# The first attention unit in two halves, and the first v tile's products in two parts, in a three-stage attention and gated-MLP kernel

### What does this kernel compute?

```python
# attention: 2 batches, 8 heads, 768 positions, head_dim 64, chunks of 32 queries
for c in range(nc):                      # 8 memory keys + 16 left + 32 own + 8 right
    scores = scale * np.matmul(q_c, k_full.transpose(0, 1, 3, 2))
    a = np.exp(scores - np.max(scores, axis=-1, keepdims=True))
    a = a / (np.sum(a, axis=-1, keepdims=True) + 1e-09)
    out[:, :, c_start:c_end] = np.matmul(a, v_full)
# x: (2, 768, 512)
h = gelu(x @ w_in)                       # d_ff 1024
u, v = h[..., :512], h[..., 512:]
v_n = (v - mu) / np.sqrt(var + 1e-06) * g_ln
v_s = np.einsum('ts,bsd->btd', w_sg, v_n) + b_sg[None, :, None]
x = x + (u * v_s) @ w_out
h = np.maximum(x @ w_in2, 0.0)           # d_ff 1024
conv_out = conv over 3 positions of h
out = (h * sigmoid(conv_out)) @ w_out2
```

### What does the change do?

Unit 0's chain is run per half of head pairs, each half with score, transpose and value banks of its own. The first v tile's eight matmuls with high weights are issued after attend of unit 0, and its four with low weights two units' work later. Warm-up matmuls go from 10 to 7, the others from 32 to 19. Scores(1) uses the ordinary banks. v_win of unit 0 is loaded ahead of the first weight chunks, the low split of chunk 1 goes from GpSimd to VectorE, and chunks 2 to 4's low splits move a unit.

```diff
--- before.py
+++ after.py
@@ -64,9 +64,12 @@
 QK_RING, V_RING, A_RING, M_RING = 2, 2, 2, 4
-WARM_UP, WARM_N = 10, 416
-FILL_FIRST, FILL_SCORES, FILL_TRANSPOSES, FILL_VALUES = 14, 8, 4, 6
-SCORES, SCORES_1, TRANSPOSED, VALUES, F_RING = 4, 2, 0, 6, 3
+WARM_UP, WARM_N = 7, 416
+FILL_FIRST, FILL_VALUES = 16, 3
+SCORES, TRANSPOSED, VALUES, F_RING = 4, 0, 6, 3
+HALF_SCORES, HALF_TRANSPOSED, HALF_VALUES = (4, 2), (0, 1), (6, 2)
 F_ORDER = (("v", 0), ("v", 1), ("v", 2), ("u", 0, 0), ("v", 3), ("u", 0, 1), ("v", 4), ("u", 0, 2),
            ("v", 5), ("u", 0, 3), ("v", 6), ("u", 1, 0), ("v", 7), ("u", 1, 1), ("v", 8), ("u", 1, 2),
@@ -94,7 +97,7 @@
 SPLIT_X = {2: (5,), 3: (7,), 5: (10,), 6: (12,)}
 SPLIT_AT = {j: i for at in (SPLIT_EXP, SPLIT_X) for i in at for j in at[i]}
 LO_AFTER = {i: SPLIT_X.get(i, ()) + SPLIT_EXP.get(i + 1, ()) for i in range(2, NU)}
-LO_AFTER.update({0: (0, 1), 1: (2, 3) + SPLIT_EXP[2]})
+LO_AFTER.update({1: (2, 3), 2: SPLIT_EXP[2] + SPLIT_X[2] + SPLIT_EXP[3]})
 N_RAW = C_SG + 3
 RAW_SLOT = [j if j < C_SG else C_SG + (j - C_SG) % (3 if j < C_O else 2) for j in range(N_CHUNK)]
 RAW_PREV = [max([k for k in range(j) if RAW_SLOT[k] == RAW_SLOT[j]], default=None) for j in range(N_CHUNK)]
@@ -104,7 +107,7 @@
 def load_order():
-    first = [("qk", 0), ("qk", 1), ("chunk", 0), ("chunk", 1), ("v", 0), ("chunk", 2), ("chunk", 3),
+    first = [("qk", 0), ("qk", 1), ("v", 0), ("chunk", 0), ("chunk", 1), ("chunk", 2), ("chunk", 3),
              ("qk", 2), ("v", 1), ("qk", 3), ("chunk", 4), ("chunk", 5)]
     events = []
     for p in range(NU):
...
@@ -329,13 +344,26 @@
             return t[:, :, n * TQ:(n + 1) * TQ].rearrange("p (g r) t -> p g r t", g=2)
-        def scores_bank(n):
-            return SCORES_1 if n == 1 else SCORES
         def scores_at(n):
-            bank = scores_bank(n)
-            return psum[:, bank:bank + 2, 0:NP * KEYS].rearrange("p s (j k) -> p s j k", j=NP)
+            return psum[:, SCORES:SCORES + 2, 0:NP * KEYS].rearrange("p s (j k) -> p s j k", j=NP)
+        def half_scores_at(g):
+            bank, c0 = HALF_SCORES[g], 2 * g * KEYS
+            return psum[:, bank:bank + 2, c0:c0 + 2 * KEYS].rearrange("p s (j k) -> p s j k", j=2)
...
@@ -425,16 +453,12 @@
                 kind, i = F_ORDER[f][:2]
                 if f >= F_RING:
                     pe.wait_ge(free_f, f - F_RING + 1)
-                elif f_bank(f) in (SCORES_1, SCORES_1 + 1):
-                    pe.wait_ge(shifted, 2)
+                else:
+                    pe.wait_ge(x_full, 1)
                 if kind == "v":
-                    def weights_ready(t):
-                        pe.wait_ge(w_lo, C_V + t + 1)
                     pe.wait_ge(x_lo, i + 1)
                     last = product(f_bank(f), P, HALF_FF, lambda h, t: x_r[:, h, t, i * P:(i + 1) * P],
-                                   lambda h, t: wv_r[:, h, t, :], KT, weights_ready if i == 0 else None)
+                                   lambda h, t: wv_r[:, h, t, :], KT)
                 else:
                     d = F_ORDER[f][2]
@@ -456,37 +480,63 @@
-            def scores(n):
-                s, bank = n % QK_RING, scores_bank(n)
-                if n == 2:
-                    pe.wait_ge(shifted, 1)
-                elif n > 2:
-                    pe.wait_ge(shifted, n)
-                if n == 0:
+            def first_v(lows):
+                for t in range(KT):
+                    if lows:
+                        pe.wait_ge(w_lo, C_V + t + 1)
+                    else:
+                        pe.wait_ge(w_hi, C_V + t + 1)
+                        if t < 2:
+                            pe.wait_ge(x_lo_a, 1)
+                        else:
+                            pe.wait_ge(x_lo, 1)
+                    for a in range(1 if lows else 2):
+                        last = nc.tensor.matmul(psum[:, f_bank(0), :], x_r[:, a, t, 0:P], wv_r[:, 1 if lows else 0, t, :],
+                                                start=(not lows and t == 0 and a == 0),
+                                                stop=(lows and t == KT - 1))
+                if lows:
+                    last.then_inc(tile_f, 1)
+            def pair_scores(s, p, bank):
+                at_q = p * (TQ + KEY_COLS)
+                for c in range(NC):
+                    at_k = at_q + TQ + KEY_AT[c]
+                    for e in range(2):
+                        rows = slice(D * e, D * e + D)
+                        last = nc.tensor.matmul(
+                            psum[CHUNK * c:CHUNK * c + CHUNK, bank + e, p * KEYS:(p + 1) * KEYS],
+                            qk_sb[rows, s, at_q + CHUNK * c:at_q + CHUNK * (c + 1)],
+                            qk_sb[rows, s, at_k:at_k + KEYS], start=True, stop=True)
+                return last
+            def half_scores(g):
+                if g == 0:
                     pe.wait_ge(qk_first, 16)
                 else:
-                    pe.wait_ge(qk_in[s], 16 * (n // QK_RING + 1))
+                    pe.wait_ge(qk_in[0], 16)
+                pair_scores(0, 2 * g, HALF_SCORES[g])
+                pair_scores(0, 2 * g + 1, HALF_SCORES[g]).then_inc(scored if g else scored_a, 1)
+            def scores(n):
+                s = n % QK_RING
+                if n == 1:
+                    pe.wait_ge(shifted_a, 1)
+                else:
+                    pe.wait_ge(shifted, n)
+                pe.wait_ge(qk_in[s], 16 * (n // QK_RING + 1))
                 for p in range(NP):
-                    if n == 0 and p == NP // 2:
-                        pe.wait_ge(qk_in[0], 16)
...
+                    last = pair_scores(s, p, SCORES)
                 last.then_inc(scored, 1)
             def transposes(n):
-                if n == 0:
-                    pe.wait_ge(ident_ok, 2)
-                if n >= 1:
-                    pe.wait_ge(at_copied, n)
+                pe.wait_ge(at_copied, n)
+                if n == 1:
+                    pe.wait_ge(at_copied_a, 1)
                 for e in range(2):
                     pe.wait_ge(normed, 2 * n + e + 1)
                     for g in range(2):
@@ -495,49 +545,82 @@
                                                    p_sb[:, n % A_RING, e, 2 * g * KEYS:2 * (g + 1) * KEYS], ident[:, :])
                     last.then_inc(transposed, 1)
+            def half_transposes(g):
+                if g == 0:
+                    pe.wait_ge(ident_ok, 2)
+                else:
+                    pe.wait_ge(shifted, 1)
+                pe.wait_ge(normed, g + 1)
+                for e in range(2):
+                    last = nc.tensor.transpose(psum[:, HALF_TRANSPOSED[g], (2 * e + g) * TQ:(2 * e + g + 1) * TQ],
+                                               p_sb[:, 0, e, 2 * g * KEYS:2 * (g + 1) * KEYS], ident[:, :])
+                last.then_inc(transposed, 1)
+            def values(n, g, bank):
+                s = n % V_RING
...
+            def half_attend(g):
+                if g == 0:
+                    pe.wait_ge(v_in[0], 16)
+                    pe.wait_ge(at_copied_a, 1)
+                else:
+                    pe.wait_ge(at_copied, 1)
+                values(0, g, HALF_VALUES[g]).then_inc(attended if g else attended_a, 1)
             def attend(n):
-                s = n % V_RING
-                pe.wait_ge(v_in[s], 16 * (n // V_RING + 1))
+                pe.wait_ge(v_in[n % V_RING], 16 * (n // V_RING + 1))
                 pe.wait_ge(at_copied, n + 1)
-                if n >= 1:
-                    pe.wait_ge(x_full, n)
...
-                last.then_inc(attended, 1)
-            def keep_busy(times):
+                pe.wait_ge(x_full, n)
+                if n == 1:
+                    pe.wait_ge(x_full_a, 1)
+                values(n, 0, VALUES)
+                values(n, 1, VALUES).then_inc(attended, 1)
+            def keep_busy(times, bank):
                 for _ in range(times):
-                    nc.tensor.matmul(psum[:, f_bank(0), 0:WARM_N], warm[:, 0:P], warm[:, :], start=True, stop=True)
-            for i in range(ATTN_STEPS):
+                    nc.tensor.matmul(psum[:, bank, 0:WARM_N], warm[:, 0:P], warm[:, :], start=True, stop=True)
+            half_scores(0)
+            half_scores(1)
+            keep_busy(FILL_FIRST, VALUES)
+            half_transposes(0)
+            scores(1)
+            half_transposes(1)
+            half_attend(0)
+            half_attend(1)
+            keep_busy(FILL_VALUES, TRANSPOSED)
+            first_v(False)
+            transposes(1)
+            scores(2)
+            attend(1)
+            scores(3)
+            first_v(True)
+            transposes(2)
+            f_tile(f_slots(3)[0])
+            attend(2)
+            for i in range(4, ATTN_STEPS):
                 v, u = f_slots(i)
-                if i == 0:
-                    scores(0)
-                    keep_busy(FILL_FIRST)
-                    scores(1)
-                    keep_busy(FILL_SCORES)
-                elif 2 <= i < NU:
```

(150 more changed lines are left out.)

### What did one profiled run look like?

How to read it: one execution, slowest core, us unless ns; L and a number is a source line. 1 busy time by engine, 2 the same in 40 slices (tenths; PEclk the granted TensorE clock), 3 DMA queues, 4 the chain that set the end, 5 groups by cost and what they waited for, 6 DMA issues and landing times.

```text
span 328.7 us, 7309 instructions
## 1 busy us (share of the span) xinstructions
PE 323.9 (99%) x3138; PEld 294.6 (90%) x3138; DVE 176.1 (54%) x266; ACT 139.1 (42%) x238; POOL 112.5 (34%) x130
## 2 busy tenths in 40 slices
PE   8999999999999999999999999999999999999996
PEld 4677888888899999999999999999999988888886
DVE  1655544554378479985434334899999970000000
ACT  2554454444658542000022226988888841010101
POOL 1766244222169887762388770000000000000000
PEclk9999999999999999999999999999999999999999
DMA  7987556542030001200013220111110002010101
GB/s 285 408 309 267 183 214 228 208 150 68 2 114 0 2 0 32 66 33 2 0 32 90 71 64 11 26 63 32 32 35 0 0 2 96 32 66 32 65 32 67
DMA packets 11265, 28.09 MB, mean 85 GB/s; under 512 B 1504, under 2 KB 1760, under 8 KB 11232
## 3 DMA queue, kind: packets, MB, share of 16 engines
q1 hardware_dynamic: 11232, 27.61, 24.4%
HBM read 24.46 MB, written 3.15 MB: 84 GB/s over the span
## 4 chain that ended last, share of the span: by engine, by line
PE 98%; DVE 1%; issue 0%; POOL 0%; ACT 0%; POOLq 0%
PE psum L418 87%; PE psum L511 4%; PE psum L478 3%; PE psum L520 2%; PE psum L494 2%; PE psum L454 1%; DVE x_r L655 0%; DVE x_r L653 0%; POOL warm L941 0%; ACT ob L927 0%; POOLq L1059 0%
## 5 line engine op out<-in xcount | busy, mean ns | idle before, releaser
L418 PE MATMUL psum<-y_r,i_hi 128*128 128x384 f32 x256 | 64.9, 334 | 0.0
L418 PE MATMUL psum<-sg_r,vn_r 128*128 128x384 f32 x288 | 50.1, 334 | 0.0
L418 PEld LDWEIGHTS psum<-sg_r,vn_r 128*128 128x128 f32 x288 | 49.9, 188 | 0.0
L418 PEld LDWEIGHTS psum<-y_r,i_hi 128*128 128x128 f32 x256 | 46.2, 188 | 0.0
L418 PE MATMUL psum<-y_r,i_lo 128*128 128x384 f32 x128 | 42.8, 334 | 0.0
L418 PE MATMUL psum<-wv_r,x_r 128*128 128x512 f32 x144 | 36.1, 398 | 0.9 <-issue 0.5
L418 PE MATMUL psum<-x_r,wu_r 128*128 128x384 f32 x192 | 36.2, 341 | 0.0
L876 ACT ACTIVATE y_r<-yw 128x384 fp32r<-128x384 f32 x16 | 8.4, 526 | 61.6 <-DVE yw L715 61.6
L418 PEld LDWEIGHTS psum<-x_r,wu_r 128*128 128x128 f32 x192 | 33.2, 188 | 0.4
L418 PE MATMUL psum<-gated_r,wo_r 128*128 128x384 f32 x192 | 33.4, 334 | 0.0
L418 PEld LDWEIGHTS psum<-gated_r,wo_r 128*128 128x128 f32 x192 | 33.3, 188 | 0.0
(11 more groups left out here) (85 smaller groups left out, 531.8 us busy)
## 6 DMA issues: line engine op xcount, KB each, us to landing
raw<-weights SPq DMA_DIRECT2D x29, 256.0 KB, 2.6
qk_sb<-qk SPq DMA_DIRECT2D x11, 656.0 KB, 6.4
v_sb<-v_win SPq DMA_DIRECT2D x12, 512.0 KB, 4.1
result<-ob SPq DMA_DIRECT2D x11, 256.0 KB, 2.0
raw_e<-weights SPq DMA_DIRECT2D x8, 256.0 KB, 7.1
qk_sb<-qk SPq DMA_DIRECT2D x2, 328.0 KB, 3.0
b_bc<-b_sg SPq DMA_DIRECT2D x1, 384.0 KB, 3.8
result<-ob SPq DMA_DIRECT2D x2, 128.0 KB, 2.0
```

The lines of the kernel that those rows point to most:

```text
L418: last = nc.tensor.matmul(psum[0:m, bank, 0:n], stat(a, t), mov(b, t), start=(t == 0 and i == 0), stop=(t == tiles - 1 and i == 2))
```

### How long did it take before?

| | |
|---|---|
| median of 3 runs | 331.75 us (328.75 to 332.02) |
| profiled execution's own time | 330.55 us |
| span in the profile | 328.7 us |
| busy: PE, DVE, ACT, POOL | 323.9, 176.1, 139.1, 112.5 us |
| PE busy, 0 to 5 us of the span | 3.78 us |
| PE busy, 20 to 25 and 25 to 30 us | 4.74 and 4.36 us |
| DMA share, 5 to 20 us | 1.01 to 1.03 |
| granted TensorE clock | 1.00 |

### What happened to the run time?

Change in run time: +0.82%.

| | before | after |
|---|---|---|
| median of 20 executions each | 329.98 us (328.75 to 332.02) | 332.41 us (331.67 to 334.77) |
| ratio after / before | | 1.0082, 95% interval 1.0067 to 1.0096 |
| profiled execution's own time | 330.55 us | 331.82 us |
| start of v tile 1 | 21.45 us | 23.70 us |

The change makes the kernel slower by 0.8%. The 331.75 us of before, from which the prediction subtracted, was the median of three executions; over 20 it is 329.98. A fall to 330.4 was forecast; the time rose to 332.41.

A forecast was written before the change was run, and what follows sets the result against it. TensorE was taken to bound the kernel, busy 246.12 us of the last 248. 331.75 minus 1.1 us saved by v tile 1 gave 330.6, shaded to 330.4 us for the spread of measured times; range 328.0 to 332.4.

The forecast's parts named there:

- The sum itself: Front up to v tile 1: waits on splits, unit 2's vector work and 1.4 us of x parts give 20.3, against 21.45.
- the last high product at 14.3: First v tile: four ScalarE splits of 0.67 us, with unit 1's exponential and two half copies between, end it at 14.3 us.
- From there the gain should last: From v tile 1 onward: same TensorE sequence and waits as before, so the 1.1 us saved should reach the end.
- The way to a slower end: Front: fewer warm-up matmuls and three fillers bring short gaps and lower clock, about 2 us net, 333.8 us; chance 0.05.
- the 8.3 predicted: Unit 0's first transposes: latency alone would allow about 7.5 us, but 16 fillers ahead make it 8.3.
- move of about 1.1 us down: Whole kernel: v tile 1 starting near 20.3 instead of 21.45 us takes 1.1 us off 331.75, giving 330.6.

### Why was the prediction wrong?

- **Main cause: late instruction blocks.** The prediction let only semaphores and the fillers' own length hold TensorE. But TensorE's instructions came during the run in packets of 16 KB, one for every 256 instructions, and in the changed kernel TensorE stood idle for 1.96 us, from 12.2 to 14.16 us, before a filler that waits for nothing, at the boundary of such a block. The block's packet ended at 12.56, and TensorE went on 1.60 us later. In ten traces of this kernel and its variants, all 16 gaps of over 0.5 us at such boundaries ended 1.22 to 1.60 us after an instruction packet's end, and no boundary whose packet had ended 1.4 us or more before had one. Two things made the block late, in about equal parts. TensorE's instructions are packed closer: before, instructions 193 to 448 took from 8.77 to 13.09 us, 4.3 us, with 12 fillers among them; after, from 9.40 to 11.87, 2.5 us, with fillers only at the very end. And the packet started 2.2 us after instruction 193 instead of 0.5, at 11.60 instead of 9.29. An estimate from these times: either one alone would have left a gap of 0.4 to 0.6 us instead of 2.3 between two starts. The first follows from the change. Why the packet waited longer is open: the DMA engines were full in both kernels (share 1.03 and 1.05 from 8 to 12 us).

- **The clock adds to the price.** Behind the gap the granted clock was 0.51 from 14.0 to 17.4 us, that is 1.2 GHz, and the eight high products took 3.59 us. In a variant with the warm-up and fillers in twice as many matmuls of half the width, and with two transfers (v_win of unit 1 and the weight chunks from the fifth on) held back on SyncE, they started at 12.52 and took 2.16. So the gap put them 1.77 us later and the clock cost 1.43, together 3.2 us, which is just the difference of v tile 1's start between the two (23.70 and 20.50). The Trainium skill, TensorE: Matmul & The Clock Gate, Part 1: The HAM clock gate, says that a monitor sets the array's clock to one of two levels by how busy TensorE has been. The trace agrees: the fall comes at the end of two nearly idle microseconds, and in none of the runs whose gaps had so far stayed under 1 us.

- **The sum itself was close, for a TensorE that always has its next instruction.** The prediction put v tile 1 at 20.3 us and the last high product at 14.3. With gaps of only 0.77 and 0.94 us and full clock, the variant just named had v tile 1 at 20.50 and its high products done at 14.68. That it is so close is in part luck, as the sum has no such gaps. What failed is the step that only semaphores, and the fillers' own length, hold TensorE. In the kernel as changed the high products ended at 17.88 and the tile started at 23.70, 2.25 us later than before. The medians differ by 2.43, but the two profiled executions only by 1.27: that of before lost 0.9 us (between two starts) at a late block of its own, at 28.6 us, which the changed one did not, and lies 0.6 us above its median, the changed one 0.6 below.

- **"From there the gain should last" held for the loss instead.** The profiled execution's own time minus the start of the first scores behind the first u tile is 296.3 us before (330.55 minus 34.22) and 296.1 after (331.82 minus 35.68). So in these two executions all that was lost was lost in the first 36 us. But even an early front need not last: the variant that had v tile 1 at 20.50 met a late block at 26 us, lost 2.73 us there, and ended at 333.07.

- **The way to a slower end was named for another reason.** The prediction feared short gaps from fewer warm-up matmuls and fillers, with a lower clock, at 333.8 us, with a chance of 0.05. The lower clock did come, but through one long gap. With nearly the same filler columns in finer pieces and nothing else changed, the high products ran at full clock (2.34 us, behind an idle of 0.54), so the number of fillers did not lower it. In the profiled execution the loads of the fillers in front came only every 0.35 us up to 7.3 us and every 0.18 from there, where the kernel before changed pace at about 6.5; the 16 fillers took 3.94 us, and the first transposes started at 9.06 instead of the 8.3 predicted. Fewer warm-up matmuls are not shown to be the cause: with the same seven, the form with the first v tile whole changed pace at 5.9 us and had its first transposes at 8.33.

- **The other parts.** With the order of the first transfers put back the kernel took 332.42 us, the same. With the first v tile whole again it took 333.48, so the early high products are not what costs; without them it was 1.1 us slower still, with an idle of 2.55 us instead of 1.96 as a part of that. With 1 MB of weights not transferred, the packet behind instruction 449 came 2.35 us earlier in the changed kernel with finer fillers (15.25 against 17.60) and 2.5 us earlier in the kernel before (13.94 against 16.43). So transfers ahead do delay these packets. The medians went from 333.77 to 331.87 and from 329.49 to 329.37, but the intervals are too wide to call the first a gain.

- **The starting point was 1.8 us too high.** 331.75 was the median of three executions, 329.98 that of 20. The prediction's move of about 1.1 us down from 331.75 to 330.6, and 330.4 in the end, thus ended above the 329.98 of before.

- **Open:** when a block is asked for, and what decides how long its packet waits. The wait from the start of instruction 193 to the first packet was 0.5 us before, 2.2 after, 1.8 with finer fillers, 3.6 with 14 instructions more. In all ten traces that packet started either at 8.5 to 9.3 us or at 11.5 to 11.8, never between, though instruction 193 started anywhere from 6.7 to 9.4. Taking 512 KB out of the queue ahead did not shorten the first wait. Nor are full DMA engines the whole answer: with the two transfers held back, their share was 0.41 and 0.60 in the microseconds from 14 and 15 us, and the packet behind instruction 449, reached at 11.65, still started only at 16.93. No traced run of the changed work was free of these gaps. The nearest evidence of what the halves are worth is v tile 1 at 20.50 against 21.45, and three executions with the two transfers held back that kept their full clock: they took 329.78, 330.01 and 330.66 us, against 329.54 for the kernel before beside them. They show no gain, and a fourth with a clock of 0.999 took 332.00.

### What carries over to other kernels?

Read an idle of "issue" on TensorE before an instruction that waits for nothing as a possible late instruction block: look for instruction packets on the DMA rows and count instructions between such gaps. Small matmuls eat instructions fast (256 in 2.5 us here), and fillers that look like waste can be what gives the next block time to come while the DMA engines are full. Closing one such gap only by moving it is no gain: judge by the timed total, and look at the next blocks.

### What did the runs show of the hardware that was not expected?

- TensorE's instructions came during the run in 16 KB packets, most of them of about 1 us, and TensorE went on 1.22 to 1.60 us after a late packet had ended.
- The packet for the block behind instruction 705 started up to 7.6 us after instruction 449 (10.63 to 18.20, with 14 more warm-up instructions and DMA engines that were full up to 18 us). In the kernel before it was 3.3 us, and 0.7 with 1 MB less to transfer.
- An idle of 1.66 us, from 29.2 us, left the clock whole in the kernel before with 1 MB less to transfer; its stretch:

```profile
29.00:31.00 2.00, 0.34 (x2) 0.18 (x2) 0.90 (x2) 0.82 (x2) 1.76 (x2) 1.00 0.77 301
```

One of 1.76 us, from 16.0 us, lowered it in the changed kernel with finer fillers and the same cut:

```profile
16.00:18.00 2.00, 0.28 (x21) 0.28 (x20) 1.27 (x3) 1.05 (x2) 0.81 (x1) 1.00 0.74 219
18.00:20.00 2.00, 2.00 (x102) 1.75 (x95) 1.90 (x5) 0.10 (x1) 1.38 (x3) 0.79 0.91 287
20.00:22.00 2.00, 2.00 (x9) 1.60 (x8) 1.28 (x2) 1.72 (x3) 1.84 (x2) 0.50 0.93 360
```

Which idle lowers the clock was not to be read from its length here.
